# Attention scores in two TensorE passes: the second pass on 64 rows by areas of 512, 512 and 128 columns

**Profiler page.** The page is one execution under the profiler, slowest core; times in us unless marked ns, Lnnn a source line. Parts: engine busy times, 40 slices in busy tenths (PEclk is TensorE's granted clock), DMA queues, the critical chain, the costliest instruction groups (busy, mean ns, idle before and its releaser), DMA issues.

```text
span 679.5 us, 11241 instructions
## 1 busy us (share of the span) xinstructions
PE 672.6 (99%) x4206; PEld 663.0 (98%) x4206; DVE 433.8 (64%) x590; ACT 417.1 (61%) x748; POOL 460.6 (68%) x454
## 2 busy tenths in 40 slices
PE   8999999999999999999999999999999999999998
PEld 7999999999999999999999999999999999999998
DVE  4889898988989866511798056215993364137961
ACT  4888787887878876634554466335454565354541
POOL 5887877878797547674764766666665666666653
PEclk9999999999999999999999999999999999999999
DMA  7634527073552233444544554444444544535432
GB/s 178 172 79 118 131 63 191 11 184 76 117 140 54 81 96 103 130 130 119 139 126 110 140 170 126 133 129 121 128 124 124 171 124 131 132 100 150 124 99 88
DMA packets 42230, 82.64 MB, mean 122 GB/s; under 512 B 6464, under 2 KB 9024, under 8 KB 42176
## 3 DMA queue, kind: packets, MB, share of 16 engines
q1 hardware_dynamic: 39712, 79.06, 44.3%
q10 hardware_dynamic: 2464, 2.85, 1.3%
HBM read 79.50 MB, written 2.40 MB: 121 GB/s over the span
## 4 chain that ended last, share of the span: by engine, by line
PE 95%; ACT 1%; DVE 1%; DMA 1%; SPq 0%; POOL 0%; issue 0%; POOLq 0%
PE ps L784 21%; PE ps L785 21%; PE ps L786 21%; PE ps L747 11%; PE ps L734 10%; PE ps L724 6%; PE ps L725 6%; DMA q_raw<-in_qT 1%; ACT prob L422 1%; ACT big_hi L418 1%; DVE big_lo L583 1%; DVE prob L576 0%; DVE prob L698 0%; PE ps L856 0%; ACT w_hi L412 0%
## 5 line engine op out<-in xcount | busy, mean ns | idle before, releaser
L388 POOL TENSOR_TENSOR w_lo<-k_raw,w_hi 128x512 fp32r<-128x512 f32 x204 | 267.6, 1320 | 160.6 <-ACT w_hi L412 160.5
L412 ACT CAST w_hi<-k_raw 128x512 fp32r<-128x512 f32 x204 | 125.2, 619 | 135.1 <-PE ps L786 123.7
L784 PE MATMUL ps<-xt_hi,w_hi 128*128 128x384 f32 x480 | 161.3, 336 | 0.0
L785 PE MATMUL ps<-xt_lo,w_hi 128*128 128x384 f32 x480 | 160.4, 334 | 0.0
L786 PE MATMUL ps<-xt_hi,w_lo 128*128 128x384 f32 x480 | 160.3, 334 | 0.0
L576 DVE TENSOR_SCALAR_CACHE_REDUCE prob<-ps 128x1152 f32<-128x1152 f32 x72 | 97.6, 1356 | 25.6 <-PE ps L725 22.8
L784 PE MATMUL ps<-big_hi,w_hi 128*128 128x384 f32 x336 | 113.2, 337 | 0.0
L786 PE MATMUL ps<-big_hi,w_lo 128*128 128x384 f32 x336 | 112.9, 336 | 0.0
L785 PE MATMUL ps<-big_lo,w_hi 128*128 128x384 f32 x336 | 112.9, 336 | 0.0
L418 ACT CAST big_hi<-ps 128x512 fp32r<-128x512 f32 (+1 forms) x144 | 89.0, 641 | 37.5 <-PE ps L734 36.4
L583 DVE TENSOR_TENSOR big_lo<-ps,big_hi 128x512 fp32r<-128x512 f32 (+1 forms) x144 | 102.1, 750 | 1.6 <-ACT big_hi L418 0.6
(11 more groups left out here) (64 smaller groups left out, 939.4 us busy)
## 6 DMA issues: line engine op xcount, KB each, us to landing
k_raw<-in_w_stream SPq DMA_DIRECT2D x204, 256.0 KB, 2.7
k_raw<-in_kT SPq DMA_DIRECT2D x30, 288.0 KB, 4.5
q_raw<-in_qT SPq DMA_DIRECT2D x30, 288.0 KB, 5.7
v_raw<-in_v SPq DMA_DIRECT2D x16, 288.0 KB, 6.0
out_x<-prob ACTq DMA_DIRECT2D x12, 192.0 KB, 3.6
inv_wide<-inv_rows SPq DMA_DIRECT2D x8, 144.0 KB, 4.1
inv_wide<-inv_rows SPq DMA_DIRECT2D x8, 128.0 KB, 3.8
inv_rows<-row_cols SPq DMA_DIRECT2D x32, 1.1 KB
```

Source lines behind the costliest of these rows:

```text
L388: g.tensor_tensor(w_lo[:, s, :], w_raw[:, s, :], w_hi[:, s, :].bitcast(F32), ALU.subtract).then_inc(w_ready.sem, 1)
L412: a.copy(w_hi[:, s, :], w_raw[:, s, :]).then_inc(whi_ok.sem, 1)
L784: mm(dst, wh, hi_of(k), start=first and n == 0, stop=False)
L785: mm(dst, wh, lo_of(k), start=False, stop=False)
```

**Timings so far.**

- time, median of 3 runs: 681.81 us (680.85 to 682.44)
- profiled execution: its own time: 681.26 us
- profiled execution: span: 679.5 us
- busy: PE, PEld, DVE, ACT, POOL: 99%, 98%, 64%, 61%, 68%
- granted TensorE clock: 1.00

**Reference program.**

```python
def _attn_ref(q, k, v):
    q_pool = q.reshape(B, H, S // 2, 2, D).mean(axis=3)
    scores = (1.0 / np.sqrt(D)) * np.matmul(q_pool, k.transpose(0, 1, 3, 2))
    scores = scores - np.max(scores, axis=-1, keepdims=True)
    attn = np.exp(scores)
    attn = attn / (np.sum(attn, axis=-1, keepdims=True) + 1e-09)
    return np.matmul(attn, v)
# x = attn_out as [1152, 512]
# h = x @ w_in; g = softplus(h); x = g @ w_out                       (512 -> 2048 -> 512)
# xn = x / rms(x) * rms_g; out = (silu(xn @ w_gate) * (xn @ w_val)) @ w_out   (512 -> 1536 -> 512)
```

**Change tried.** The scores now lie in 1152 consecutive columns of PSUM, in areas of 512, 512 and 128 keys. The first pass (`qt_hi` on 128 rows) runs over all areas, and then the second pass multiplies `qt_lo` with the keys' high part alone, on 64 rows; the product of the two low parts is left out. For the first area the high part stays in rows 0 to 63; for the other two `kt` holds the high part in rows 64 to 127 and the low part in rows 0 to 63, so that the second pass of the first area takes the lower half of the array's rows and that of the other two the upper half. The copy that makes the high part fills both halves as before; the subtraction on GpSimd becomes two instructions (64x512 and 64x640 in place of 64x1152).

```diff
-SC = 384
-NG = S // SC
+AREAS = ((0, 512), (512, 1024), (1024, S))
+NG = len(AREAS)
+SC = AREAS[0][1]
+KEYS_LOW = ((slice(D, 2 * D), slice(0, SC)), (slice(0, D), slice(SC, S)))
...
-        ps_s = ps[:, 0:NG * BANK].rearrange("p (g c) -> p g c", g=NG)[:, :, 0:SC]
+        ps_s = ps[:, 0:S]
+        ps_s1 = ps[:, NG * BANK:NG * BANK + S]
...
-                low = slice(D, P)
-                g.tensor_tensor(kt[low, par, :], k_raw[low, par, :], kt[low, par, :].bitcast(F32), ALU.subtract).then_inc(pool_self.sem, 1)
-                pool.wait_ge(pool_self.sem, pool_self.more())
+                for low, cols in KEYS_LOW:
+                    g.tensor_tensor(kt[low, par, cols], k_raw[low, par, cols], kt[low, par, cols].bitcast(F32),
+                                    ALU.subtract).then_inc(pool_self.sem, 1)
+                pool.wait_ge(pool_self.sem, pool_self.more(len(KEYS_LOW)))
...
-                for gi in range(NG):
-                    if apart:
-                        pe.wait_ge(first_split.sem, first_split.more())
-                    for par, t in heads:
-                        keys = kt[:, par, gi * SC:(gi + 1) * SC]
-                        cols = slice(t * P, (t + 1) * P)
-                        end = par == heads[-1][0]
-                        mm(dst[:, gi], qt_hi[:, par, cols], keys, start=par == heads[0][0], stop=False)
-                        done = mm(dst[:, gi], qt_lo[:, par, cols], keys, start=False, stop=end)
+                for par, t in heads:
+                    for gi, (c0, c1) in enumerate(AREAS):
+                        if apart:
+                            pe.wait_ge(first_split.sem, first_split.more())
+                        mm(dst[:, c0:c1], qt_hi[:, par, t * P:(t + 1) * P], kt[:, par, c0:c1],
+                           start=par == heads[0][0], stop=False)
+
+                for par, t in heads:
+                    for gi, (c0, c1) in enumerate(AREAS):
+                        high = slice(0, D) if gi == 0 else slice(D, P)
+                        done = mm(dst[:, c0:c1], qt_lo[high, par, t * P:(t + 1) * P], kt[high, par, c0:c1],
+                                  start=False, stop=par == heads[-1][0])
                 done.then_inc(s_full.sem, 1)
```

More of the change, by code:

```diff
@@ L108, in attention_mlp_program @@
         ps = ctx.enter_context(nc.psum_tensor("ps", [P, 8 * BANK], F32))
-        ps_s = ps[:, 0:NG * BANK].rearrange("p (g c) -> p g c", g=NG)[:, :, 0:SC]
-        ps_s1 = ps[:, NG * BANK:2 * NG * BANK].rearrange("p (g c) -> p g c", g=NG)[:, :, 0:SC]
+        ps_s = ps[:, 0:S]
+        ps_s1 = ps[:, NG * BANK:NG * BANK + S]
         PV0 = 2 * NG * BANK
@@ L472, in _ @@
                     act.wait_ge(first_in.sem, first_in.more(2 * 16))
-                cols = slice(gi * SC, (gi + 1) * SC)
+                cols = slice(*AREAS[gi])
                 a.copy(kt[:, 0, cols], k_raw[:, 0, cols]).then_inc(first_hi.sem, 1)
@@ L575, in maximum @@
                 dve.wait_ge(s_full.sem, s_full.more())
-                d.tensor_scalar(p_tile(k).rearrange("p (g c) -> p g c", g=NG), src,
+                d.tensor_scalar(p_tile(k), src,
                                 -0.5 / D ** 0.5, None, ALU.mult, ALU.min,
@@ L624, in _ @@
             dve.sem_inc(const_pool.sem, 1)
-            low = slice(D, P)
             for gi in range(NG):
-                cols = slice(gi * SC, (gi + 1) * SC)
+                low, cols = slice(D, P) if gi == 0 else slice(0, D), slice(*AREAS[gi])
                 dve.wait_ge(first_hi.sem, first_hi.more())
```

**Estimate beforehand.** TensorE was taken to bound the attention stage. Saving 0.15 us a tile, less two changes of rows at 0.05 us each, left 0.05 us, times 80 a gain of 4 us: 678 us expected, between 667 and 698.

**Outcome.** New time over old: 1.0064, so slower.

The kernel became slower: 685.8 us (685.46 to 686.55) against 681.34 us (680.85 to 682.44) before, ratio 1.0064 with a 95% interval of 1.0052 to 1.0076. The profiled execution spans 684.7 us, against 679.5 before, at a granted clock of 1.00.

What follows compares the result with a forecast made beforehand.

Steps and rivals of the forecast that it cites:

- The change between 128 and 64 rows: Score passes on TensorE: switching the rows in use, twice a pass, allowed at 0.05 us a change.
- Concurrency: Second score pass: the array's halves run two 512-column matmuls at once, so about 0.34 us instead of 0.53.
- The narrow area: Both score passes: the 128-column matmul takes about 0.10 us, within passes of 0.58 and 0.34 us.
- The rest: VectorE (busy 36.4 of 40 us) and GpSimd (32.1) won't take the gain back; most of 4 us should show.
- The strongest counter-argument: Score passes: each change of rows empties the array, exposing some 0.16 us; 14 us slower, 696 us; slower overall 0.40.
- no concurrency with cheap changes: Second score pass: the halves do not run side by side; about 12 us slower, 694 us; slower overall 0.40.

**Why the prediction was wrong.**

The forecast was a gain of about 4 us, to 678 us, with a slower outcome at 0.40. The kernel took 685.8 us against 681.34, about 4.5 us slower: inside the range of 667 to 698, on the other side of no change. TensorE bounds the attention stage, as was said, and the time is the sum of three terms on it. The step that failed is the price of changing between 128 and 64 rows.

- **The change between 128 and 64 rows, sized at half: the step that failed.** "I allow 0.05 us a change", twice a pass, 8 us in all; no row showed it. With the whole second pass on one half of the array, one area after another on 64 rows, the kernel took 702.19 us; with the same areas one after another on all 128 rows it took 686.14 us. The 16.05 us between them are 0.22 us a tile or 0.11 us a change on average. The 64-row matmuls themselves hand over as fast as the others (0.24 us for 512 columns against 0.23), so the price lies in the changes. The weight loads show it: in the changed kernel they stand still for 0.19 us before the second pass in each of the 72 tiles, and for about as long before the transposes in 64. With two more changes in each tile and the same matmuls the kernel lost another 24.6 us. By the Trainium skill, "TensorEngine Tiling (Array Packing)", section "Key Properties", changing the tiling mode drains TensorE; the trace agrees that the loads wait, but the ends of matmuls are modelled, so whether the array is quite empty is not shown.
- **Concurrency, right in kind.** One of the two 512-column matmuls was to be free if the halves of the array run side by side, 0.24 us a pass or 19 us. They do. With all three areas put on the same half the loss against the kernel before was 20.3 us instead of 4.5, so running side by side is worth 15.8 us, 0.20 us in each of 80 passes. By the Trainium skill, "TensorEngine Tiling (Array Packing)", section "Key Properties", different tiles of the array can load weights and multiply in parallel; this trace agrees, with two 64x512 matmuls of 0.49 us each inside 0.50 us and their two loads inside 0.19 us.
- **The narrow area, right in kind, sized at twice.** Its 128 columns were to take 0.10 us, 0.05 us more than at the rate of the wide areas, in each of the two passes (0.58 and 0.34 us both hold it): 8 us in all. The transposes' rows were read as a bound of 0.12 us, and the sum used 0.10 without saying why. With both passes on all 128 rows, and with the areas as in the change, the kernel took 686.14 us, 4.2 us more than before; with the areas of 384 columns put back as well, it took the time of before. In the trace it is the matmul behind the narrow one that is late: 0.45 us instead of 0.39. That holds where a wide score matmul follows; the narrow one ahead of the transposes delays them by about 0.01 us. That the cause is the next weight load is read from where the records lie, and not tested.
- **The rest, right.** VectorE, ScalarE and GpSimd did not take over the bound: PE is busy for 40.00 of 40 us after, VectorE for 35.1. With the order pass after pass, the new keys' layout and the two subtractions kept, but the areas of 384 columns and the 128 rows back, the kernel took the time of before (ratio 0.9997, 0.9987 to 1.0007).

| term | forecast, us | measured, us |
|---|---|---|
| side by side | -19 | -15.8 |
| narrow area | +8 | +4.2 |
| changes of rows | +8 | +16.05 |
| sum | -3 (-4 by its rounding) | +4.5 |

The measured terms are the steps of one path, from the kernel before to wide areas on 128 rows, to 64 rows on one half, to both halves. So their sum is the measured loss by construction and confirms nothing; another order of the steps could share it out otherwise, above all between the narrow area and the changes. The main cause is that the side-by-side halves earn just what two changes of rows in a tile cost (15.8 against 16.05 us), so that the 4.2 us of the 128-column area are left as a net loss. That the forecast missed by just the 8 us of the changes is luck: its concurrency was about 3 us too good and its narrow area about 4 us too dear, and these two errors cancel.

The strongest counter-argument it gave, an emptying of the array at each change, had the right place. It had been priced at 0.16 us a change; the measured 0.11 was enough to turn the sign. The other way to a loss, no concurrency with cheap changes, was put at 12 us; by the forecast's own terms it is 0.24 - 0.05 = 0.19 us a pass, 15 us. With concurrency taken away the loss was 20.3 us, as the changes weren't cheap.

It stays open how much of the narrow area's price is the weight load alone; the run that removed it also gave each area its own PSUM bank again. Areas of 384 columns with the second pass on 64 rows were not tried either.

**What to carry to other kernels.**

Running 64-row matmuls side by side on the two halves of TensorE has to earn the way in and out of that mode: here the two cost 0.22 us together, and a stay with one 512-column pair and one 128-column matmul won back just these. A longer stay should pay, but none was tried. Before cutting columns unevenly, look at what follows the narrow piece: here the 0.06 us of 128 columns did not cover a weight load of 0.19 us, and the wide matmul behind it was late. And where a forecast hangs on one price that no row shows, find the price at which the sign turns and ask whether the plausible ones straddle it: by the forecast's other terms, 0.15 us saved a pass with two changes, it was 0.075 us a change; by the measured ones, with two changes in each of 72 tiles, it is (15.8 - 4.2) / 144 = 0.08 us.

**What the runs showed of the hardware.**

- Two matmuls of 64 rows and 512 columns on different halves, into different PSUM banks, ran side by side in 0.50 us. On one half they ran one after another: from the second pass to the transposes it took 0.73 us for 0.48 in one tile, and by the times of the runs 0.20 us a pass more.
- Going from 128 rows to 64 and back cost 0.22 us a tile, 0.11 us a change on average, seen as a standstill of 0.19 us in the weight loads. By the starts of the matmuls, going in took about 0.15 us of it and going out 0.11. Two further changes around single 128-column matmuls cost 0.34 us a tile.
- A 64-row fp32r matmul of 512 columns handed over after 0.24 us, one of 128 rows after 0.23.
- A 128-column fp32r matmul on 128 rows delayed the 512-column one behind it by about 0.05 us (0.45 for 0.39 us in the records). The narrow one ahead of the transposes delayed them less: from their start to the first value product it took 0.91 us, against 0.90 before.
